# The front of a fused three-layer kernel: gate products first, composite weights between the pieces, low parts by TensorE and ScalarE

## What was changed

The gate products (transposes and decay broadcast) come first on TensorE; no composite is computed before the list begins. Each composite is cut into single matmuls (`cM.J.K`: rows M, column part J, contraction tile K) that stand between the pieces in RAMP. Its low part is no longer a subtraction on VectorE: TensorE adds the negated high part into the same PSUM bank (`cl`, a product with a negated identity), and ScalarE copies what is left. The order of loads on ScalarE's queue changes: three weight pieces, the output gates, then the composites' operands. RAMP also takes in steps of the second layer and of the next batch's first pieces that stood in BATCH. The spatial weights are laid out by halves, so that `sp0.0` waits for seven pieces and not all ten. Casting the gate sums into parts goes to ScalarE, zeroing the rows to VectorE, and the 24 small diagonal products become two.

```diff
-RAMP = """w0 kw0 kw1 D0 S0 w1 O0 D1 S1 w2 kw2 O1 D2 kw3 S2 w3 D3 O2 S3 w4 D4 xt0 xt1 xt2 O3 kw4 u0 S4 w5 v0 D5 O4 u1 kw5 u2 S5
-w6 w7 u3 O5 v1 v2 xt3 xt4 xt5 w8 c2 w9 v3 v4 v5 u4 u5 vend c3"""
+RAMP = """kw0 c0.0.0 c0.0.1 c0.0.2 c0.1.0 c0.1.1 D0 c0.1.2 c1.0.0 S0 w3 cl0.0 c1.0.1 cl0.1 D1 O0 kw1 c1.0.2 c1.1.0 kw2 c1.1.1 S1
+w4 c1.1.2 c2.0.0 cl1.0 D2 O1 kw3 c2.0.1 c2.0.2 S2 c2.1.0 w5 c2.1.1 cl1.1 c2.1.2 D3 O2 cl2.0 c3.0.0 cl2.1 S3 c3.0.1 w6
+kw4 c3.0.2 xt0 O3 cl3.0 c3.1.0 D4 kw5 c3.1.1 S4 c3.1.2 xt1 xt2 D5 cl3.1 O4 u0 S5 v0 O5 D0+ v1 xt3 xt4 xt5 kw0+ S0+ v2
+v3 v4 v5 u1 D1+ u2 vend O0+ u3 u4 u5 sp0.0 w7 kw1+ kw2+ sp0.1 sp1.0 S1+ sig+ w8 sp1.1 D2+ O1+ w9 gated0 sp2.0 sp2.1
+sp3.0 sp3.1 gated1 sp4.0 S2+ sp4.1 gated2 u6 gated3"""
...
+        W_SP0 = -(-(ends[2] + NC * HF) // PW)
...
             sp.wait_ge(rows_st, 64)
-            sp.wait_ge(ones_set, 2)
+            sp.wait_ge(rows_zero, 1)
             decays(0)
...
-            pool.memset(RL[:, :, :, :, :], 0.0).then_inc(ones_set, 1)
...
+            def composed_lo(m, j):
+                act.wait_ge(c_rest, 2 * m + j + 1)
+                act.activation(c_dst(1, m, j), c_psum(m, j), ACT.Copy).then_inc(c_lo, 1)
...
             act.wait_ge(consts, 11)
+            for n in range(NST):
+                piece(n)
+            act.dma_start(Y[:, :, :], A["oN"][0, :, :].rearrange("(c p) n -> p c n", p=P)).then_inc(o_ld, 16)
             act.dma_start(wcat, A["wcat"].rearrange("p (k n) -> p k n", k=KT)).then_inc(c_ld, 16)
             act.dma_start(wout_t, A["wout_t"].rearrange("p (k n) -> p k n", k=KT)).then_inc(c_ld, 16)
-            act.dma_start(Y[:, :, :], A["oN"][0, :, :].rearrange("(c p) n -> p c n", p=P)).then_inc(o_ld, 16)
-            for n in range(2):
-                piece(n)
-            composed_hi(0)
+            act.activation(neg[:, :], ident[:, :], ACT.Copy, scale=-1.0).then_inc(neg_set, 1)
+            act.wait_ge(gsum, 2)
+            act.activation(parts[:, 0, :], AB, ACT.Copy).then_inc(gparts, 1)
+            weight_hi(0)
+            act.wait_ge(gless, 2)
+            act.activation(parts[:, 1, :], t2, ACT.Copy).then_inc(gparts, 1)
+            for n in range(1, NST):
+                weight_hi(n)
+            ogate(0)
+            act.activation(lx[:, 0, 0:1], mhalf[:, :], ACT.Exp).then_inc(exp_table, 1)
             act.wait_ge(gtr, 1)
...
-            ogate(0)
-            act.activation(lx[:, 0, 0:1], mhalf[:, :], ACT.Exp).then_inc(exp_table, 1)
-            composed_hi(1)
             act.wait_ge(gtr, 2)
             act.activation(ebc[:, :, :], psE[:, 0:GB].rearrange("p (c n) -> p c n", c=NS), ACT.Exp).then_inc(cols, 1)
+            for n in range(NST, NST + 2):
+                piece(n)
...
-            def composed_lo(m):
-                for j in range(2):
-                    dve.wait_ge(c_hi, 2 * m + j + 1)
-                    V.tensor_tensor(c_dst(1, m, j), c_psum(m, j), c_dst(0, m, j).bitcast(f32), ALU.subtract).then_inc(c_lo, 1)
...
+            V.memset(RL[:, :, :, :, :], 0.0).then_inc(rows_zero, 1)
             gc = Chain(dve, gchain, 0, 99)
...
-                for i in range(NS):
-                    V.tensor_scalar(diag[:, g, i * B * HH:(i + 1) * B * HH].rearrange("p (b h) -> p b h", b=B), own,
-                                    gend[:, i:i + 1], None, ALU.mult).then_inc(gdecay, 1)
+                V.tensor_tensor(diag[:, g, :].rearrange("p (i b h) -> p i b h", i=NS, b=B),
+                                own.unsqueeze(1).to_broadcast([BH, NS, B, HH]),
+                                gend[:, :].unsqueeze(2).unsqueeze(3).to_broadcast([BH, NS, B, HH]), ALU.mult).then_inc(gdecay, 1)
...
+            for n in range(NST):
+                weight_lo(n)
             dve.wait_ge(cols, COLS_SET)
-            composed_lo(0)
-            composed_lo(1)
             body()
...
+            def compose(m, j, kt):
+                bk = take("c", 0, m, j) if kt == 0 else bank[BANK["c", 0, m, j]]
+                c = c_cols(j)
+                if (m, j, kt) == (0, 0, 0):
+                    pe.wait_ge(c_ld, 32)
+                x = mm(bk[:, 0:c.stop - c.start], wout_t[0:xrow(kt), kt, m * P:m * P + P], wcat[0:xrow(kt), kt, c],
+                       start=(kt == 0), stop=(kt == KT - 1))
+                if kt == KT - 1:
+                    x.then_inc(ring_full, 1)
+
+            def composed_rest(m, j):
+                pe.wait_ge(c_hi, 2 * m + j + 1)
...
+                mm(bank[BANK["c", 0, m, j]][:, 0:c.stop - c.start], neg[:, :], c_dst(0, m, j), start=False,
+                   skip_group_check=True).then_inc(c_rest, 1)
...
-            pe.wait_ge(c_ld, 32)
-            compose(0)
             pe.wait_ge(consts, 11)
             pe.wait_ge(gstack, 2)
...
-            compose(1)
-            pe.wait_ge(gdecay, 2 * NS)
+            pe.wait_ge(gdecay, 2)
             for g in range(2):
                 x = mm(psE[half(g), 0:GB], onesf, diag[:, g, :])
             x.then_inc(gtr, 1)
-            pe.wait_ge(cols, COLS_SET)
             body()
...
-    weights = [moe_w_in[:, DU:], moe_w_in[:, :DU], moe_w_spatial.T]
+    weights = [moe_w_in[:, DU:], moe_w_in[:, :DU], moe_w_spatial.T[:, :HF], moe_w_spatial.T[:, HF:]]
```

More of the change, by code:

```diff
@@ L111 @@
 _when = {5: -3, 6: -2, 2: -1}
-for n, k in enumerate((3, 4, 7, 2)):
-    use = ("c", 0, n // 2, n % 2)
+for j, k in enumerate((7, 2)):
+    use = ("c", 0, 0, j)
     BANK[use], BEFORE[use], AT[use] = k, None, len(AT)
-    if k in _used:
-        _used[k], _when[k] = use, len(BANK)
+_used[2], _when[2] = ("c", 0, 0, 1), 0
 def _take(use, among):
@@ L132 @@
         uses = [(name, b, *at)]
-    elif name == "c":
-        uses = [(name, b, at[0], j) for j in range(2)]
+    elif name == "c" and at[0] and at[2] == 0:
+        uses = [(name, b, *at[:2])]
     else:
@@ L138 @@
         _take(use, RINGS)
-        if name != "sp":
+        if name not in ("sp", "c"):
             AT[use] = len(AT)
-    if name == "sp" and at[1]:
-        AT["sp", b, at[0]] = len(AT)
+    if name == "sp" and at[1] or name == "c" and at[0] and at[2] == KT - 1:
+        AT[(name, b, *at[:2]) if name == "c" else (name, b, at[0])] = len(AT)
     if name == "q":
@@ L184, in build @@
             [w[:, a:a + k * n].rearrange("p (k n) -> p k n", k=k) for w in (w_his, w_los)] for a, (k, n) in zip(ends, WCOLS + COLS))
+        wsp = [w.rearrange("p t (f n) -> p (t f) n", f=2) for w in wsp]
         wo_sb = sb("wo_sb", [P, 2, DM])
+        neg = sb("neg", [P, P], f32r)
         X = sb("X", [P, 5, S], f32r)
@@ L290, in build @@
         gscan, gless, gsum, gcopy = sem("gscan"), sem("gless"), sem("gsum"), sem("gcopy")
+        rows_zero, neg_set, c_rest = sem("rows_zero"), sem("neg_set"), sem("c_rest")
         gtr, gdecay, cols = sem("gtr"), sem("gdecay"), sem("cols")
@@ L480, in _ @@
             pool.memset(ones, 1.0).then_inc(ones_set, 1)
-            pool.wait_ge(ones_set, 1)
-            pool.memset(RL[:, :, :, :, :], 0.0).then_inc(ones_set, 1)
-            pool.wait_ge(ones_set, 2)
             i_, m_ = t2[0:BH, :], AB[0:BH, :]
@@ L566, in weight_hi, with composed_hi @@
                 act.activation(w_his[:, piece_cols(n)], raw(n), ACT.Copy).then_inc(w_hi, 1)
-            def composed_hi(m):
-                for j in range(2):
-                    act.wait_ge(ring_full, ring_at("c", 0, m, j))
-                    act.activation(c_dst(0, m, j), c_psum(m, j), ACT.Copy).then_inc(c_hi, 1)
+            def composed_hi(m, j):
+                act.wait_ge(ring_full, ring_at("c", 0, m, j))
+                act.activation(c_dst(0, m, j), c_psum(m, j), ACT.Copy).then_inc(c_hi, 1)
+            def composed_lo(m, j):
+                act.wait_ge(c_rest, 2 * m + j + 1)
+                act.activation(c_dst(1, m, j), c_psum(m, j), ACT.Copy).then_inc(c_lo, 1)
             def ogate(b):
@@ L633, in _ @@
                     weight_hi(at[0])
-                if name == "c":
-                    composed_hi(at[0])
+                if name == "c" and at[2] == KT - 1:
+                    composed_hi(*at[:2])
+                if name == "cl":
+                    composed_lo(*at)
                 if name == "D":
@@ L834, in body @@
                         weight_lo(at[0])
-                    if name == "c":
-                        composed_lo(at[0])
                     if name == "S":
@@ L902, in _ @@
             dve.wait_ge(gsum, 2)
-            V.tensor_copy(parts[:, 0, :], AB).then_inc(gparts, 1)
             dve.wait_ge(gparts, 1)
-            gc.step(V.tensor_tensor(t2, AB, parts[:, 0, :], ALU.subtract))
-            gc.wait()
-            V.tensor_copy(parts[:, 1, :], t2).then_inc(gparts, 1)
+            V.tensor_tensor(t2, AB, parts[:, 0, :], ALU.subtract).then_inc(gless, 1)
             dve.wait_ge(gparts, 2)
@@ L988, in states @@
                 pe.wait_ge(kw_ready, m + 1)
-                if m == 0:
-                    pe.wait_ge(c_lo, 2)
                 wait(pe, o_read, 4 * m)
@@ L1003, in apply @@
                 if m == 0:
```

(26 more changed lines are left out.)

## The program it belongs to

```python
# 1: gated recurrence per head (8 heads of 40), here in chunks of 64 and 128 tokens
m_new = np.maximum(f_gate[:, :, t] + m, i_gate[:, :, t])
f_stab, i_stab = np.exp(f_gate[:, :, t] + m - m_new), np.exp(i_gate[:, :, t] - m_new)
C = f_stab * C + i_stab * outer(vt, kt);  n = f_stab * n + i_stab * kt
y[:, :, t] = sigmoid(o_gate) * (C @ qt) / np.maximum(np.abs(n @ qt), 1.0)
# 2: spatial gating, x is 768 x 320 per batch
h = np.maximum(x @ w_in, 0.0)              # 320 -> 1024
u, v = h[..., :512], h[..., 512:]
v_n = (v - mean(v)) / np.sqrt(var(v) + 1e-06)
gated = u * (w_spatial @ v_n + b_spatial)  # 768 x 768 over tokens
x = gated @ w_out                          # 512 -> 320
# 3: four causal attention experts of width 64, two of them by a gate per token
logits = x @ w_gate
q, k, v = x @ wq[e], x @ wk[e], x @ wv[e]
out += weight_e * (softmax(causal(q @ k.T / 8)) @ v @ wo[e])
```

## The kernel as it stood

| | before |
|---|---|
| median of 3 runs | 604.65 us (602.47 to 609.52) |
| profiled execution, own time | 608.64 us |
| span in the profile | 606.8 us |
| mean granted TensorE clock | 0.972 |
| PE / DVE / ACT / POOL busy | 574.2 / 346.8 / 227.1 / 228.4 us |

### One profiled run, no edit

How to read it: one execution, slowest core, us unless ns; L and a number is a source line. 1 busy time by engine, 2 the same in 40 slices (tenths; PEclk the granted TensorE clock), 3 DMA queues, 4 the chain that set the end, 5 groups by cost and what they waited for, 6 DMA issues and landing times.

```text
span 606.8 us, 16246 instructions
## 1 busy us (share of the span) xinstructions
PE 574.2 (95%) x6834; PEld 481.4 (79%) x6834; DVE 346.8 (57%) x849; ACT 227.1 (37%) x506; POOL 228.4 (38%) x341
## 2 busy tenths in 40 slices
PE   0958979999999999999999999999999999999998
PEld 0457837999976879999986779999977779999775
DVE  8477767655557536755567446755567354222761
ACT  0423335221246436221256436122346343113652
POOL 7022222343247612432257502433167411311781
PEclk9955989999999999999999999999999999999999
DMA  8345650311320010312320010312000010000001
GB/s 283 106 127 145 170 157 3 91 48 48 91 65 1 3 65 4 93 46 60 77 67 1 13 55 4 92 47 46 1 2 2 23 44 1 0 1 1 2 2 66
DMA packets 39304, 32.64 MB, mean 54 GB/s; under 512 B 28800, under 2 KB 35584, under 8 KB 39104
## 3 DMA queue, kind: packets, MB, share of 16 engines
q1 hardware_dynamic: 36720, 24.71, 15.2%
q10 hardware_dynamic: 2512, 6.89, 3.5%
HBM read 27.07 MB, written 4.52 MB: 52 GB/s over the span
## 4 chain that ended last, share of the span: by engine, by line
PE 88%; DVE 5%; issue 3%; ACT 2%; DMA 2%; ACTq 0%; SPq 0%
PE tb L935 37%; PE sA L935 27%; PE sB L935 8%; PE ob L935 8%; PE tb L1109 6%; DMA OT<-in_wout_t 2%; ACT RU L678 1%; DVE nmax L866 1%; PE tb L1034 1%; DVE AR L735 1%; ACT pt L668 0%; DVE Mst L716 0%; DMA AR<-in_i_gate 0%; DVE Mst L711 0%; DVE w_lo L757 0%
## 5 line engine op out<-in xcount | busy, mean ns | idle before, releaser
L935 PE MATMUL tb<-w_hi,VK 128*128 128x384 f32 x288 | 79.9, 343 | 0.1
L935 PEld LDWEIGHTS tb<-w_hi,VK 128*128 128x128 f32 x288 | 52.7, 188 | 1.1 <-issue 0.3
L505 POOL TENSOR_TENSOR KVN<-KVN,ecol 128x320 f32<-128x320 f32 x24 | 19.7, 823 | 83.3 <-DMA KVN<-in_kvN 68.5
L935 PE MATMUL tb<-w_lo,VK 128*128 128x384 f32 x144 | 48.5, 337 | 0.0
L531 POOL TENSOR_TENSOR rstd<-ve,mhalf 128x1 f32<-128x1 f32 x24 | 13.8, 575 | 80.7 <-DVE ve L829 80.6
L866 DVE TENSOR_REDUCE nmax<-sA 128x1 f32<-128x640 f32 (+3 forms) x48 | 32.0, 709 | 19.0 <-PE sA L935 19.0
L547 POOL TENSOR_SCALAR rr<-rs 128x2 f32<-128x2 f32 x48 | 10.7, 224 | 75.2 <-DVE wins L807 39.1
L511 POOL TENSOR_TENSOR AR<-AR,rden 128x320 f32<-128x320 f32 x24 | 17.5, 728 | 49.0 <-DVE rden L742 49.0
L549 POOL TENSOR_TENSOR rr<-rr,mone 128x2 f32<-128x2 f32 x48 | 34.1, 710 | 4.0
L852 DVE TENSOR_TENSOR tb<-tb,bias 128x384 f32<-128x384 f32 x24 | 13.6, 566 | 35.6 <-PE tb L935 35.5
L820 DVE BATCH_NORM_STATS2 bst<-pt 128x6 f32<-128x512 f32 x24 | 16.6, 691 | 30.0 <-ACT pt L627 30.0
(11 more groups left out here) (228 smaller groups left out, 1637.0 us busy)
## 6 DMA issues: line engine op xcount, KB each, us to landing
qkT<-in_qkT SPq DMA_DIRECT2D x48, 160.0 KB
KVN<-in_kvN SPq DMA_DIRECT2D x24, 320.0 KB, 4.6
stage<-in_weights ACTq DMA_DIRECT2D x10, 384.0 KB, 4.1
out<-outb SPq DMA_DIRECT2D x24, 160.0 KB, 1.8
Y<-in_oN SPq DMA_DIRECT2D x3, 960.0 KB, 5.0
late<-in_wcat ACTq DMA_DIRECT2D x1, 1158.0 KB, 8.0
Y<-in_oN ACTq DMA_DIRECT2D x1, 960.0 KB, 12.5
OT<-in_wout_t ACTq DMA_DIRECT2D x1, 768.0 KB, 10.4
```

The lines of the kernel that those rows point to most:

```text
L505: pool.tensor_tensor(kN[:, r, :, :], kN[:, r, :, :], wcol, ALU.mult).then_inc(kw_ready, 1)
L935: return nc.tensor.matmul(out, lhsT, rhs, start=start, stop=stop, **kw)
```

## Timing with the edit

Faster: a run takes 2.6% less time than it did.

The changed kernel takes 590.17 us (median of 5 runs, 589.57 to 595.0) against 604.65 us; the ratio is 0.9739, with an interval of 0.969 to 0.9788 (the two medians alone would give 0.9761). The profiled execution took 595.0 us at a span of 592.8 us and is the longest of the five; its span is 14.0 us under that of before, and 13.4 us of that lie in the front: the first copy of the composed value projection on ScalarE starts at 131.03 us, before at 144.45 us.

What follows compares the result with a forecast made beforehand. The prediction took the front to be bound by TensorE's waits, and later stretches by TensorE's own work. Its terms, 7 - 4 + 8 - 1 = 10 us gained, gave a forecast of 594.5 us, range 586 to 604.

Steps and rivals of the forecast that it cites:

- What bounds the front: From 31.08 to 60.70 us TensorE waits for ScalarE and VectorE, 9.6 us idle; later its own work is the bound.
- The first decay piece at 24 us, 7 us gained: In the head, gate work leaves its place behind the composites; first decay piece near 24 instead of 31.08 us: 7 us gained.
- lower price: Composite matmuls were priced at about 0.75 to 0.88 us a matmul half; 0.75 is the lower figure.
- The composites hidden in the gaps, 4 us of the 7 given back: Composites fall into the recurrence's gaps; of roughly 13 us moved 9 count as hidden, so 4 us are given back.
- the two terms: The 7 us gained at the first decay piece and the 4 us given back for composites not hidden in gaps.
- 8 us by the clock: A fuller TensorE holds its clock: of 20.8 us busy at about half clock, an estimated 8 us come back.
- 1 us lost by the low parts: Eight added low-part matmuls at 0.41 us or less, under 3 us in all, partly in gaps: 1 us lost.
- TensorE is full afterwards: Behind the recurrence TensorE has no room, so the whole sum of 10 us lies on the path.

## Looking back

### Why the prediction was right

The change was forecast at 594.5 us, within 586 to 604; it took 590.17 us, ratio 0.9739 (0.969 to 0.9788). The main cause of the gain is that the composites run as single matmuls in TensorE's waits between the pieces of the recurrence. With the composites put back as blocks, and all the rest of the change kept, the kernel took 610.7 us, 1.0042 times the kernel before (1.0009 to 1.0074). But the cause doesn't act alone: with the interleave as the only change the kernel took 599.69 us, 0.9893 times before, under half of the gain.

- **What bounds the front** (the prediction: waits, and after 91 us TensorE's own work). Right for the kernel before: 9.6 us idle between 30.3 and 60.7 us, at a clock of 0.59 and 0.50; in the changed kernel 0.07 us, at the full level from about 35 us on.
- **The first decay piece at 24 us, 7 us gained.** It started at 27.04 us, 4.0 us sooner. The prediction counted four composite matmuls ahead of it; the changed list has five there. Their operands, loaded last, came at 19.29 us, and the five took 7.75 us. The 0.75 us a record that the prediction took for its lower price is the mean of 12 wide and narrow records in the head of the kernel before (8.97 us); the six wide ones ahead of the first piece took 0.96 us each (5.78 us), at the half level.
- **The composites hidden in the gaps, 4 us of the 7 given back.** Too cautious by the trace: hardly a wait is left between 30.3 and 60.7 us, and TensorE's idle time up to the end of the front (the first copy of the composed value projection, at 144.45 us before and 131.03 us after) fell by 8.3 us (28.55 to 20.25) where the two terms make 3. But the 8.3 us hold the other parts of the change too; with the interleave as the only change the idle time of the front stayed at 29.2 us.
- **8 us by the clock.** The size was near: with the low parts left on VectorE the changed kernel has the same 1846 matmul records up to the end of the front as the kernel before, and TensorE is busy with them for 108.32 us against 115.90 us, 7.6 us; with only the order of the list changed, in an execution whose clock rose earlier, for 105.53 us. Raising the clock with idle work did not pay: with 30 matmuls whose result nobody uses in the same waits, the clock rose to 0.89 and 0.78 and the time stayed (0.9996, 0.9956 to 1.0037), while TensorE was busy for 6.0 us more.
- **1 us lost by the low parts.** Not settled. The eight added matmuls cost TensorE 2.5 us of busy time (110.78 against 108.32), under the 3 us named. With the low parts as a subtraction on VectorE again, the changed kernel had a span of 592.1 us against 592.8, which fits the term; the medians, 595.46 and 590.17 us, point to a gain of the move instead, and the ratios, 0.9807 (0.975 to 0.9865) and 0.9739 (0.969 to 0.9788), overlap.
- **"TensorE is full afterwards"**, so that the sum has only these four terms. This is the step that was missing from the sum: the pulled-forward steps of the next batch had no term, nor had the smaller items of the change. With the steps put back the kernel took 600.89 us, 0.9888 times before (0.9854 to 0.9922), and TensorE waited 5.5 us for one decay exponential that stood behind the second layer's last v tile in ScalarE's order. The gap opens when the composites move ahead: with the interleave alone, TensorE's idle time behind 60.7 us rises from 4.6 to 8.1 us, while ScalarE and VectorE go through these tiles. The steps pulled forward close it only together with the rest of the change: with the order of the list alone 7.2 us remain, in the changed kernel 2.7.

So the gain is no sum of parts. The interleave alone gives 0.9893 times before, the interleave with the next batch's steps 0.9889, the interleave with everything but these steps 0.9888, everything but the interleave 1.0042, and all together 0.9739. Nothing is gained without the interleave, and the other 1.5% come only when the pulled-forward steps and the rest are both there. TensorE's idle time up to the end of the front shows the same: 28.55 us before, 29.2 with the interleave alone, 29.6 with the next batch's steps on top of it, 24.6 with everything but these steps, 20.25 in the changed kernel. Of the 9.4 us between 29.6 and 20.25, 3.0 are in the head, where the wait for 24 small products on VectorE, 3.94 us, fell to 0.59 us when two products took their place; most of the others are three waits for VectorE and GpSimd behind 60.7 us, of 2.5, 2.0 and 1.7 us. Which item took those away stays open: the load order, the casts moved to ScalarE and the spatial weights by halves were not run by themselves.

That a sum of 10 us came near the 14.5 us measured is in part luck: the first piece gained 3 us less than was counted, and what the pulled-forward steps bring in company was not counted at all.

### What to carry to other kernels

Independent work that stands as a block ahead of a chain of dependent pieces was worth more here as single instructions between them, for it filled the waits and kept the clock up at once. Before moving such work, ask which other gap it fills now: taking it away there opened a new wait, and the gain was only whole when that gap got other work too. A part that brings nothing on top of another (the pulled-forward steps on the interleave, 0.9889 against 0.9893) can still carry over half of the gain when the rest is there (0.9739 with them, 0.9888 without), so undo each part of a change as well as adding it alone. And before two profiles are compared, see whether the same records take the same time in both: one execution can differ from the next by its clock.

### What the runs showed of the hardware

Raising the granted clock from 0.59 and 0.50 to 0.89 and 0.78 over 30 us with 30 unused matmuls left the time at 0.9996 of before (0.9956 to 1.0037); TensorE's busy time up to the end of the front rose by 6.0 us.

The small tiles do run faster at the full level, though not twice as fast. The 32 records of one chunk's scores, 40x64, in the kernel before:

```profile
32.29 0.69 PE L935 MATMUL sA<-qkT 40*64 40x64 f32 x32 [0.78 <-ACT AR L583]
...
46.33 1.13 PE L935 MATMUL sA<-qkT 40*64 40x64 f32 x32 [0.70 <-ACT AR L583]
```

The first stand in a stretch at the full level, the second in one at half clock.

The clock does not rise at the same time in every execution. With the interleave alone and with the order of the list alone, TensorE does the same work up to the second chunk, without a break of over 0.4 us from 21.3 and 21.4 us on. It was busy for 19.75 us with the 194 records ahead of that chunk's scores in the one profile and for 14.89 us in the other, as more of them ran at the half level (the first chunk's scores took 1.13 and 0.69 us), and the second chunk's scores started at 41.05 and 36.67 us. The gap of 4.4 us is as large as that between the longest and the other runs of the interleave alone (604.14 us, and 599.07 to 599.71); as only one execution of each kernel was profiled, it is not shown that the clock makes that gap too.
